# Attention and two MLPs on one core: other first chunks, input splits moved, GpSimd's work re-ordered, second MLP's weights split in parts

**Trace summary.** One profiled execution on the slowest core, in us unless ns is written; L12 is line 12 of the kernel. 1 busy time (PEld: TensorE's weight loads), 2 busy tenths in 40 slices (PEclk: granted clock), 3 DMA queues, 4 the chain that ended last, 5 costly groups with the idle time before them and its releaser, 6 DMA issues.

```text
span 1078.3 us, 12484 instructions
## 1 busy us (share of the span) xinstructions
PE 1052.0 (98%) x4602; PEld 863.3 (80%) x4602; DVE 901.4 (84%) x1407; ACT 541.2 (50%) x918; POOL 115.7 (11%) x106
## 2 busy tenths in 40 slices
PE   9898999999999999999999999999999999999998
PEld 7776787888788788788888888888888888888886
DVE  4878988888888888888888888888888888888785
ACT  5765556655555565555555434444444344444333
POOL 1622020102002102101001001001001001000000
PEclk9998999999999999999999999999999999999999
DMA  9700122030221222213435001002001001000000
GB/s 355 268 10 19 30 69 91 21 112 39 74 100 50 74 74 77 74 54 111 145 125 185 19 1 77 1 1 77 1 1 67 11 1 58 20 1 19 20 1 39
DMA packets 30445, 69.26 MB, mean 64 GB/s; under 512 B 2992, under 2 KB 11696, under 8 KB 30384
## 3 DMA queue, kind: packets, MB, share of 16 engines
q1 hardware_dynamic: 29808, 67.55, 17.3%
q10 hardware_dynamic: 576, 0.92, 0.2%
HBM read 44.58 MB, written 23.87 MB: 63 GB/s over the span
## 4 chain that ended last, share of the span: by engine, by line
PE 67%; DVE 23%; ACT 5%; issue 2%; DMA 1%; SPq 1%; ACTq 0%; DVEq 0%
PE ps L473 22%; PE ps L474 22%; PE ps L475 22%; DVE g_lo L783 6%; DVE u L895 5%; DVE h L945 2%; DVE u L943 2%; DVE w_lo L783 2%; DMA k_sb<-in_k 1%; DVE x_lo L783 1%; ACT x_hi L607 1%; DVE h L946 1%; ACT g_hi L717 1%; DVE u L923 1%; DVE h L913 1%
## 5 line engine op out<-in xcount | busy, mean ns | idle before, releaser
L717 ACT ACTIVATE g_hi<-u 128x502 fp32r<-128x502 f32 x384 | 239.5, 624 | 409.5 <-DVE u L902 201.8
L473 PE MATMUL ps<-g_hi,wo_hi 128*128 128x502 f32 x768 | 297.8, 388 | 3.3 <-DVE g_lo L783 3.2
L474 PE MATMUL ps<-g_lo,wo_hi 128*128 128x502 f32 x768 | 300.7, 392 | 0.0
L475 PE MATMUL ps<-g_hi,wo_lo 128*128 128x502 f32 x768 | 298.7, 389 | 0.0
L783 DVE TENSOR_TENSOR g_lo<-u,g_hi 128x502 fp32r<-128x502 f32 x384 | 275.6, 718 | 14.9 <-ACT g_hi L717 14.8
L473 PE MATMUL ps<-x_hi,w_hi 128*128 128x502 f32 x672 | 265.1, 395 | 12.1 <-DVE h L945 11.1
L474 PE MATMUL ps<-x_lo,w_hi 128*128 128x502 f32 x672 | 262.9, 391 | 0.0
L475 PE MATMUL ps<-x_hi,w_lo 128*128 128x502 f32 x672 | 262.0, 390 | 0.0
L473 PEld LDWEIGHTS ps<-g_hi,wo_hi 128*128 128x128 f32 x768 | 144.8, 189 | 36.7 <-DVE g_lo L783 5.0
L474 PEld LDWEIGHTS ps<-g_lo,wo_hi 128*128 128x128 f32 x768 | 144.2, 188 | 29.8
L475 PEld LDWEIGHTS ps<-g_hi,wo_lo 128*128 128x128 f32 x768 | 144.4, 188 | 28.7
(11 more groups left out here) (93 smaller groups left out, 759.1 us busy)
## 6 DMA issues: line engine op xcount, KB each, us to landing
x_raw<-in_v SPq DMA_DIRECT2D x12, 502.0 KB, 4.4
y_dram<-y_sb SPq DMA_DIRECT2D x12, 502.0 KB, 2.7
x_raw<-y_dram SPq DMA_DIRECT2D x12, 502.0 KB, 3.7
out_y<-y_sb SPq DMA_DIRECT2D x12, 502.0 KB, 2.7
q_sb<-in_q SPq DMA_DIRECT2D x9, 512.0 KB, 14.1
k_sb<-in_k SPq DMA_DIRECT2D x9, 512.0 KB, 15.5
wo_raw<-in_w_out SPq DMA_DIRECT2D x16, 256.0 KB, 2.8
w_dram<-w_hi SPq DMA_DIRECT2D x8, 448.0 KB, 2.5
```

The costliest lines, as they stand in the source:

```text
L473: nc.tensor.matmul(dst, w_hi, m_hi, start=first, stop=False, skip_group_check=True)
L474: nc.tensor.matmul(dst, w_hi, m_lo, start=False, stop=False, skip_group_check=True)
L475: return nc.tensor.matmul(dst, w_lo, m_hi, start=False, stop=final, skip_group_check=True)
L717: nc.scalar.activation(g_hi[i][:, :], u[:, i, 0:TB], ACT.Copy).then_inc(g_hi_ready[i], 1)
```

**Old kernel.**

- time, median of 3: 1082.91 us
- profiled execution, its own time: 1080.13 us
- its span: 1078.3 us
- PE busy: 1052.0 us (98%)
- DVE busy: 901.4 us (84%)
- ACT busy: 541.2 us (50%)
- POOL busy: 115.7 us (11%)
- chain that ended last: PE 67%, DVE 23%, ACT 5%, issue 2%, DMA 1%

**Task.**

```python
qn = q / (np.linalg.norm(q, axis=1, keepdims=True) + 1e-06)
kn = k / (np.linalg.norm(k, axis=1, keepdims=True) + 1e-06)
s = kn.transpose(0, 2, 1) @ qn / tau          # 256 x 256
a = np.exp(s - s.max(-1, keepdims=True))
a /= a.sum(-1, keepdims=True) + 1e-9
x = (v @ a)[0]                                # 6016 x 256
h = x @ moe_w_in                              # 256 -> 2048
x = (h * np.clip(h + 3.0, 0.0, 6.0) / 6.0) @ moe_w_out
h = x @ moe2_w_in
r = np.maximum(h, 0.0)
out = (r * r) @ moe2_w_out
```

**Patch.** The first chunks of q and k have 2, 2 and 4 rows instead of 1, 1, 2 and 3. The first unit's inputs are loaded after the fifth chunk and split by ScalarE after the squares of chunks 4, 5 and 6 (before: after the seventh chunk, and after chunks 8, 9 and 10). GpSimd's low parts of the first MLP's weights move behind the norms, and VectorE makes the first of the four. Unit 1's block sums move behind the z parts, and its seven input splits from steps 1 to 7 (one each) to steps 4 to 7 (1, 2, 2, 2). A pair of the second MLP's weights is split in three steps: the blocks, the sums, the output weights.

```diff
-QK_CHUNKS = [1, 1, 2, 3] + [4] * 9 + [2, 2]
+QK_CHUNKS = [2, 2] + [4] * 10 + [2, 1]
-FIRST_CHUNKS = 3
-X_AFTER = 6
+FIRST_CHUNKS = 2
+X_AFTER = 4
...
-        def w2_pair(s):
+        W2_STEPS = {2: ("blocks", 0), 3: ("sums", 0), 4: ("out", 0), 5: ("out", 1), 6: ("blocks", 1), 7: ("sums", 1)}
+
+        def w2_part(s):
             uu, p = divmod(s, PAIRS)
-            return 2 * (uu - 1) + (p == 5) if 1 <= uu <= 4 and p in (2, 5) else None
-
-        def x_block(s):
+            if 1 <= uu <= 4 and p in W2_STEPS:
+                what, i = W2_STEPS[p]
+                return what, 2 * (uu - 1) + i
+            return None, None
+
+        def x_blocks(s):
             uu, p = divmod(s, PAIRS)
-            return (uu + 1, p - 1) if p >= 1 and uu + 1 < UNITS else None
+            if uu + 1 == UNITS:
+                return []
+            if uu == 0:
+                return {4: [0], 5: [1, 2], 6: [3, 4], 7: [5, 6]}.get(p, [])
+            return [p - 1] if p >= 1 else []
...
             def store_w2(p):
-                sp.wait_ge(w2_split, p + 1)
+                sp.wait_ge(w2_split, 2 * p + 2)
...
+            def store_wo2(p):
                 sp.wait_ge(wo2_split, p + 1)
...
-                n = w2_pair(s)
-                if n is not None:
+                what, n = w2_part(s)
+                if what == "sums":
                     store_w2(n)
                     if n + 1 < PAIRS:
                         load_w2(n + 1)
+                if what == "out":
+                    store_wo2(n)
+                    if n + 1 < PAIRS:
                         load_wo2(n + 1)
...
-            pool.wait_ge(summed, 2 * NSQ)
-            for i, n in enumerate((0, 2, 1, 3)):
+            def low_wi(n, at):
                 cols = slice(n * 512, (n + 1) * 512)
-                pool.wait_ge(wi_hi_ready, i + 1)
+                pool.wait_ge(wi_hi_ready, at)
                 nc.gpsimd.tensor_tensor(wi_lo[:, :, cols], wi_raw[:, :, cols], wi_hi[n][:, :, :].bitcast(F32),
-                                        ALU.subtract).then_inc(wi_split, 1)
+                                        ALU.subtract).then_inc(wi_split[n], 1)
+
+            pool.wait_ge(kscale_ready, 1)
+            low_wi(2, 2)
+            pool.wait_ge(row_ready, 1)
+            low_wi(1, 3)
+            low_wi(3, 4)
             z_half_sums(0)
+            z_half_sums(1)
+
+            pool.wait_ge(z_split, 8)
             block_sums(1)
-            z_half_sums(1)
+            last_block_sum(1)
             for s in range(NS):
                 uu, p = divmod(s, PAIRS)
                 if p == 0 and uu >= 1 and uu + 1 < UNITS:
                     block_sums(uu + 1)
-                if p == 3 and uu + 1 < UNITS:
+                if 1 <= uu <= 4 and p in (1, 5):
+                    w2_pair_sums(2 * (uu - 1) + (p == 5))
+                if p == 3 and uu >= 1 and uu + 1 < UNITS:
                     last_block_sum(uu + 1)
-                if w2_pair(s) is not None:
-                    w2_pair_sums(w2_pair(s))
...
+                if c == X_AFTER:
+                    for b in (B11, B21, B22, T1):
+                        high_x(0, b)
+                if c == X_AFTER + 1:
+                    for b in (T3, T2):
+                        high_x(0, b)
                 if c == X_AFTER + 2:
-                    for b in (B11, B21, B22):
-                        high_x(0, b)
-                if c == X_AFTER + 3:
-                    for b in (T1, T3, T2):
-                        high_x(0, b)
-                if c == X_AFTER + 4:
                     high_x(0, T4)
...
             high_wi(0)
             high_wi(2)
+            high_wi(1)
             act.wait_ge(sums_done, 1)
             nc.scalar.activation(norms[:, :], ps[:, QS, 0:C + CT], ACT.Sqrt).then_inc(roots, 1)
             nc.scalar.activation(warm[:, :], ones[:, 0:1], ACT.Exp)
-            high_wi(1)
             high_wi(3)
...
+            dve.wait_ge(wi_hi_ready, 1)
+            low(wi_lo[:, :, 0:512], wi_raw[:, :, 0:512], wi_hi[0][:, :, :]).then_inc(wi_split[0], 1)
...
-            link(nc.vector.tensor_scalar(kscale[:, :], norms[:, C:C + CT], rtau[:, :], None, ALU.mult))
+            nc.vector.tensor_scalar(kscale[:, :], norms[:, C:C + CT], rtau[:, :], None, ALU.mult).then_inc(kscale_ready, 1)
+            dve.wait_ge(kscale_ready, 1)
...
-            def low_w2(p):
-                dve.wait_ge(w2_hi_ready, p + 1)
-                low(w2_lo[:, :, :], w2_raw[:, 0:NC, :], w2_hi[:, :, :]).then_inc(w2_split, 1)
+            def low_w2(p, sums):
+                dve.wait_ge(w2_hi_ready, 2 * p + 1 + sums)
+                parts = slice(S1, S4 + 1) if sums else slice(A11, A22 + 1)
+                low(w2_lo[:, parts, :], w2_raw[:, parts, :], w2_hi[:, parts, :]).then_inc(w2_split, 1)
+
+            def low_wo2(p):
                 dve.wait_ge(wo2_hi_ready, p + 1)
                 low(wo2_lo[:, :, :], wo_raw[:, :, :], wo2_hi[:, :, :]).then_inc(wo2_split, 1)
...
                 if s < NS:
-                    if x_block(s):
-                        low_x(*x_block(s))
+                    for c in x_blocks(s):
+                        low_x(uu + 1, c)
                 if s >= 1:
                     low_part(s - 1, G12)
                 if s < NS:
-                    if w2_pair(s) is not None:
-                        low_w2(w2_pair(s))
+                    what, n = w2_part(s)
+                    if what == "out":
+                        low_wo2(n)
+                    elif what:
+                        low_w2(n, what == "sums")
```

More of the change, by code:

```diff
@@ L165, in attention_mlp_mlp @@
         wi_hi_ready = sem("wi_hi_ready")
-        wi_split = sem("wi_split")
+        wi_split = [sem(f"wi_split{n}") for n in range(NWI)]
+        kscale_ready = sem("kscale_ready")
         aT_hi_ready = sem("aT_hi_ready")
@@ L248, in attention_mlp_mlp @@
         NSQ = len(sq_groups)
-        assert max(QK_CHUNKS) <= SQ == 4 and QK_CHUNKS[-2:] == [2, 2]
+        assert max(QK_CHUNKS) <= SQ == 4 and QK_CHUNKS[-2] == 2
         block = ctx.enter_context(nc.Block())
@@ L487, in fold @@
                                      skip_group_check=True)
-                pe.wait_ge(wi_split, n)
+                pe.wait_ge(wi_split[f0 // 512 + g], 1)
                 for j in range(CT):
@@ L656, in high_wo, with high_w2 @@
                 nc.scalar.activation(wo_hi[:, p, :, :], wo_raw[:, :, :], ACT.Copy).then_inc(wo_hi_ready, 1)
-            def high_w2(p):
+            def high_w2(p, sums):
                 act.wait_ge(y_out[0], 16 * (1 + p // 2))
@@ L663, in high_w2, with high_wo2 @@
                 act.wait_ge(w2_sums, 4 * p + 4)
-                nc.scalar.activation(w2_hi[:, :, :], w2_raw[:, 0:NC, :], ACT.Copy).then_inc(w2_hi_ready, 1)
+                parts = slice(S1, S4 + 1) if sums else slice(A11, A22 + 1)
+                nc.scalar.activation(w2_hi[:, parts, :], w2_raw[:, parts, :], ACT.Copy).then_inc(w2_hi_ready, 1)
+            def high_wo2(p):
                 act.wait_ge(y_out[1], 16 * (1 + p // 2))
@@ L745, in _ @@
                 if s < NS:
-                    if x_block(s):
-                        high_x(*x_block(s))
-                    if w2_pair(s) is not None:
-                        high_w2(w2_pair(s))
+                    for c in x_blocks(s):
+                        high_x(uu + 1, c)
+                    what, n = w2_part(s)
+                    if what == "out":
+                        high_wo2(n)
+                    elif what:
+                        high_w2(n, what == "sums")
                     if z_part(s):
@@ L783, in low @@
                 return nc.vector.tensor_tensor(out_, in_, hi.bitcast(F32), ALU.subtract)
-            dve.wait_ge(tau_in, 16)
-            link(nc.vector.reciprocal(rtau[:, :], tau_sb[:, :]))
-            link(nc.vector.tensor_scalar(rtau[:, :], rtau[:, :], -1.0, None, ALU.mult))
             dve.wait_ge(first_squares, 1)
@@ L803, in _ @@
             nc.vector.tensor_tensor(acc[:, 0, :], acc[:, 0, :], acc[:, 1, :], ALU.add).then_inc(folded, 1)
+            dve.wait_ge(wi_hi_ready, 1)
+            low(wi_lo[:, :, 0:512], wi_raw[:, :, 0:512], wi_hi[0][:, :, :]).then_inc(wi_split[0], 1)
+            dve.wait_ge(tau_in, 16)
+            link(nc.vector.reciprocal(rtau[:, :], tau_sb[:, :]))
+            link(nc.vector.tensor_scalar(rtau[:, :], rtau[:, :], -1.0, None, ALU.mult))
             dve.wait_ge(roots, 1)
@@ L910, in _ @@
             for s in range(NS + 1):
+                uu = s // PAIRS
                 if s >= 1:
```

**Outcome.** Change in run time: -1.3%.

The changed kernel took 1068.05 us (median of 4 runs, 1067.39 to 1068.37) against 1082.49 us before (1081.98 to 1083.01). The ratio is 0.9866, 95% interval 0.9849 to 0.9883: faster by 14.4 us. The profiled execution took 1068.37 us, its span is 1066.6 us, TensorE is busy for 1051.9 us of it (1052.0 us in a span of 1078.3 us before), so the same matmuls stand closer together.

A forecast was written before the change was run, and what follows sets the result against it. The prediction took the kernel to be bound by TensorE. Gains of 3.5, 4 and 7 us sum to 14.5 us: 1082.9 - 14.5 = about 1068.5 us, 8 in 10 between 1063.5 and 1075.

The forecast's parts named there:

- the opening: Before the softmax: about 4.3 us saved on squares and kscale, less 0.8 us for TensorE's later start; net gain 3.5 us.
- the first steps of the first MLP: First MLP steps: most of 6.5 us of missing matmuls comes back, about 2.5 us is lost again; net gain 4 us.
- where the second MLP's weights are split: Second MLP's weights stage: TensorE's 8.0 us of waits for VectorE's h goes, less 1 us; gain 7 us.
- the step that failed: Start of the kernel: larger first chunks let TensorE begin somewhat later, put at a loss of 0.8 us.
- wait for the folded squares: Before the first score sums: input splits in ScalarE's earlier gap end the squares sooner, so TensorE's 2.29 us wait goes.
- 2 us of kscale: Ahead of the softmax: with GpSimd silent until kscale is out, kscale's 2.30 us should shrink by about 2 us.
- the thin stretch: First MLP steps: windows with 32 and 33 matmuls where 47 is normal; the 29 missing are 6.5 us.
- the crowding of steps 4 to 7: First MLP, steps 4 to 7: two splits a step and the block sums crowd VectorE, losing about 2.5 us.
- The danger that the forecast named: Steps 4 to 7: TensorE pauses, its clock stays down, while ScalarE delays the scores; about 1086 us; slower: 0.03.
- contention with GpSimd: Second MLP's weights stage: 1 us of the 8.0 us of waits was left for this, making the gain 7 us.

**Why the forecast was right, and which of its terms were not.**

The forecast was 1068.5 us from three gains: 3.5 us in the opening, 4 us in the first steps of the first MLP, 7 us where the second MLP's weights are split. Measured: 1068.05 us against 1082.49. The places were right, and nothing else in the traces moved by more than half a microsecond. The sizes were not: the traces show 5.2, 2.7 and 4.2 us, together 12.1. The main cause of the outcome is that TensorE stands idle less: it is busy for the same 1052 us in a span of 1066.6 instead of 1078.3 us, so its idle time falls from 26.3 to 14.7 us. In all three places work that TensorE waited for (VectorE's, and in the opening ScalarE's too) was moved off its path, spread over more steps, or moved away from GpSimd's instructions, which hold VectorE up. Each part alone made the kernel faster: with only the new opening it took 1074.85 us, with only the moved input splits 1077.66, with only the weights in three parts 1075.97, each against 1081.71 us.

**The opening: 3.5 us forecast, 5.2 in the trace; the step that failed is a sign.** The forecast took away TensorE's 2.29 us wait for the folded squares (the fold adds up the sums of squares) and 2 us of kscale (a two-element scale ahead of the softmax), and then gave 0.8 us back because larger first chunks would let TensorE start later. The first score matmul does start later, but by 0.13 us only (4.70 instead of 4.57 us), and the pause of 1.36 us that the kernel before makes after its first two rows is gone, so TensorE arrives at the fold 0.9 us earlier (43.01 instead of 43.92 us). That pause, in the kernel before:

```profile
7.96 35.96 PE L458 MATMUL ps<-q_sb,k_sb 128*128 128x256 f32 x164 [1.36 <-DMA k_sb<-in_k]
```

Of the 5.2 us, 3.1 lie before the sums (46.22 to 43.12 us) and 2.1 behind them. Apart from those 0.9 us, 4.3 us came as forecast. Two parts were put back one at a time in the changed kernel. With GpSimd's subtractions early again the first step started 1.6 us later in the trace (1068.94 us timed, 0.9 us above the changed kernel); with ScalarE's input splits late again, 1.2 us later (1069.55 us timed, 1.5 us above), the last square ending at 40.89 instead of 39.67 us and TensorE waiting 1.29 us for the fold. The remaining 2.4 us of the 5.2 (chunks, order of the weight splits, what the parts share) were not taken apart.

**The first steps: 4 us net forecast, 2.7 in the traces; the loss was sized too small.** The forecast said that the thin stretch (two windows with 32 and 33 matmul starts, where 47 is ordinary) holds 6.5 us, and 6.4 us were won in steps 1 to 3. It allowed 2.5 us for the crowding of steps 4 to 7; it was 3.7. This could have been counted on VectorE, whose operations stand back to back in these steps: three more input subtractions (x_lo, the low part of an input block) at 0.59 us from start to start (1.8 us), and 1.9 us in which a g_lo (the low part of the hidden values) is held by GpSimd's block sums (1.69 us in step 4 and 1.56 us in step 5 instead of 0.68). With the first three of these block sums put earlier, g_lo in step 4 fell to 0.68 us and the step from 12.44 to 11.43 us.

That moving work between steps of the same kind wins anything has two reasons in the rows. The first: GpSimd's seven instructions fell on step 1 of the kernel before, where VectorE lost 3 us to x_lo, to the g_lo behind it and to ScalarE's copy ahead of them. Step 1 before (first two rows) and in the changed kernel (third):

```profile
79.68 1.50 DVE L783 TENSOR_TENSOR x_lo<-x_raw,x_hi 128x502 fp32r<-128x502 f32 x1 [1.20 <-ACT x_hi L607]
81.11 1.72 DVE L783 TENSOR_TENSOR g_lo<-u,g_hi 128x502 fp32r<-128x502 f32 x1
...
73.94 0.68 DVE L814 TENSOR_TENSOR g_lo<-u,g_hi 128x502 fp32r<-128x502 f32 x1 [0.69 <-ACT g_hi L745]
```

The second: TensorE waited 2.5 us for that g_lo, and its clock fell. Steps 1 to 3 as one window each (columns as in the other windows), before and after:

```profile
75.15:114.36 39.21, 33.97 (x134) 26.37 (x134) 34.66 (x52) 21.74 (x42) 11.67 (x12) 0.91 0.07 20
...
69.93:102.73 32.80, 30.98 (x134) 24.72 (x134) 30.07 (x50) 19.99 (x39) 5.91 (x8) 1.00 0.09 24
```

At 1.00 the granted clock is at its upper level (2.4 GHz) throughout; a mean below that mixes in the lower one (1.2 GHz). The same 134 starts took 33.97 us busy at a mean of 0.91, and 30.98 us at 1.00. So some 3 of the 6.4 us are the clock's (an estimate from these two rows), and the rest is idle time. With only the opening changed the clock fell there too (0.74 in one window) and step 1 still took 15.39 us; with only the block sums and input splits moved, the clock was 1.00 and step 1 took 11.65 us. The danger that the forecast named did not come: the crowded steps 4 to 7 make TensorE wait, but the granted clock stays at 1.00 in all of them.

**The weights: 7 us forecast, 4.2 in the traces (4.6 with this part alone); the remainder was sized too small, and waits were counted as time.** The forecast took all 8.0 us of TensorE's waiting (for h, a sum that VectorE reads out of PSUM) away but 1 us, which it left for contention with GpSimd. 2.8 us stayed, some 2 of them in step 2 of the four units, 0.5 us each; such a step still is 11.03 us long. GpSimd's last block sum falls on the blocks' subtraction there, and the change did not move it. The kernel before (first two rows: the undivided subtraction in step 2, beside GpSimd, and in step 5, alone) and the changed kernel (GpSimd's block sum, the blocks' subtraction in step 2 beside it, and the same subtraction in step 6, alone):

```profile
182.30 1.97 DVE L783 TENSOR_TENSOR w_lo<-w_raw,w_hi 128x896 fp32r<-128x896 f32 x1
214.48 1.09 DVE L783 TENSOR_TENSOR w_lo<-w_raw,w_hi 128x896 fp32r<-128x896 f32 x1
...
174.03 1.38 POOL L399 TENSOR_TENSOR x_raw<-x_raw 128x502 f32<-128x502 f32 x1 [19.42 <-DVE x_lo L814]
174.39 1.43 DVE L814 TENSOR_TENSOR w_lo<-w_raw,w_hi 128x384 fp32r<-128x384 f32 x1
216.55 0.55 DVE L814 TENSOR_TENSOR w_lo<-w_raw,w_hi 128x384 fp32r<-128x384 f32 x1
```

GpSimd costs the subtraction 0.88 us in each unit, before (1.97 against 1.09) and after (1.43 against 0.55): over four units 3.5 us of VectorE's time, where the forecast left 1 us. And 5.2 us less waiting gave only 4.2 us: in the kernel before a step with a wait was followed by a short one (step 2 took 12.17 us, then step 3 9.95; after: 11.03, then 10.28), so a wait was partly made good in the next step.

**What no trace shows.** The sum of the traces is 12.1 us, the timed difference 14.4. The profiled execution of the kernel before took 1080.13 us, at the low end of its runs (1080.11 to 1083.18 us in all sets), while the changed kernel's took 1068.37, inside its own narrow range. Subtracting the three terms from 1080.13 gives 1068.0. So 2.3 us of the 14.4 are time that the kernel before spends in most runs but not in the traced one; with the medians of its two later sets, 1081.71 and 1081.24 us, it is 1.6 and 1.1 us. Each part alone shows such a remainder: the timed gains were 6.9 us (opening), 4.1 us (input splits) and 5.7 us (weights in three parts), together 16.6, where their own traces show 5.2, 2.6 and 4.6. So it is not a fourth term that belongs to one part. Whether any of the three parts removes it, or the new semaphores that all three kernels share, was not tested. Two traces with the old opening, of the kernels with only the input splits moved and only the weights in three parts, show the clock at 0.83 to 0.92 between 43 and 64 us; the latter has its first step 1.3 us later, the former does not (66.66 us, against 66.87 before). That this is the missing time was not tested either. The forecast met the timed value since its second and third terms were 4.1 us too large, its first 1.7 us too small, and this remainder made up the rest; that the sum agrees is luck.

**How VectorE and GpSimd meet.** A VectorE subtraction or addition of two SBUF operands (128x502 or 128x512) that is issued while a GpSimd instruction runs, with 0.1 us or more of it left, ends 0.53 to 0.60 us after that instruction ends, whatever was left of it: nearly its whole 0.59 us come afterwards. Of 231 such encounters in the eight traces 228 end so; in two the instructions started within 0.02 us of each other and VectorE was not held, and one was held longer (last section). Before the change kscale (2.30 us from 50.30, ending at 52.60 us) was held by a GpSimd instruction from 50.19 to 52.57 us; with GpSimd early again in the changed kernel it met the end of one and took 0.45 us. So the price is the rest of the instruction, in these rows anything from nothing to 2.1 us, not a share of the time. The Trainium skill, page "SBUF — State Buffer", section "Who interferes with whom", states that a VectorE instruction with two SBUF inputs contends with a GpSimd instruction that reads SBUF. The same page, section "Summary: rules for kernel authors", states that the second to issue is blocked until the first finishes. The traces agree (g_lo takes 1.69 instead of 0.68 us, ending behind GpSimd's end), but for the one that was held longer. The section "Who interferes with whom" also states that a VectorE instruction with at most one SBUF input, outside the 2-port performance modes, does not contend; here the subtraction that reads its other operand from PSUM agrees, with 0.75 us beside GpSimd and 0.75 us without.

**What to carry to other kernels.**

When GpSimd and VectorE share a stretch, price each encounter by what is left of the GpSimd instruction, and put GpSimd's work where VectorE reads PSUM or has slack. A bad place is a long GpSimd instruction just ahead of a tiny VectorE operation on the critical path: kscale took 2.30 instead of 0.23 us there. Where VectorE sets the step, count its operations step by step, on both sides of a move, and don't take a sum of TensorE's waits for the time to be won: check whether the step behind a wait is shorter than the ordinary one. Compare a trace's own time with the timed runs before sizing terms by it; here the traced run of the kernel before was 2.3 us better than the median.

**What the hardware showed that was not expected.**

A waiting VectorE operation can lose to GpSimd again: with three of GpSimd's block sums put at 56 us in the changed kernel, w_lo (a low part of the weights), issued at 55.30 us, 0.1 us before one GpSimd instruction ended, was held through the next two (1.27 and 1.08 us) and took 2.92 instead of 0.69 us. TensorE waited 2.45 us, its granted clock was 0.88 from 56 to 64 us, and step 1 began 3.0 us later; 1.0 us came back in step 4, and the span was 2.6 us longer (1069.2 against 1066.6 us). This was seen once. In other encounters VectorE came first although the next GpSimd instruction stood ready, and that one then took longer: in the kernel before, u<-u,h, issued at 77.25 us, ended 0.5 us behind a GpSimd instruction, and the next, started at 77.90 us, took 1.71 instead of 1.27 us. What decides between the two is not shown. VectorE's reciprocal of 128x258 took 1.77 us with GpSimd busy and with GpSimd silent: it was not held.
